# Moving five start-up operations of a fused attention and two-layer-pair MLP kernel from VectorE and ScalarE to GpSimd

## The diff under test

In the first step, the second unit's query-key product and its diagonal, and the decayed keys of the second, third and fourth unit, are made by POOL. DVE keeps all of the first unit, all scans and all decayed queries. ACT keeps the diagonals of the first and third unit. POOL's queue is now: product and keys of unit 1, product and keys of unit 2, diagonal of unit 1, product and keys of unit 3, diagonal of unit 3. DVE's next backward scan waits, as before, for the semaphore of the keys made with the scan before it, which POOL now raises.

```diff
--- before.py
+++ after.py
@@ -582,12 +582,19 @@
             def first_products(b):
                 rk, w, v = firsts[b]
                 pool.wait_ge(first_rk_loaded[b], 16)
-                pool.wait_ge(own_full, b - 1)
-                if b == 2:
-                    pool.wait_ge(back_done, b + 1)
-                else:
-                    pool.wait_ge(rt_done, b)
+                pool.wait_ge(prod_done, b)
+                if b > 1:
+                    pool.wait_ge(own_full, b - 1)
                 nc.gpsimd.tensor_tensor(rk_prods[b % 2], rk[:, 0], rk[:, 1], ALU.mult).then_inc(prod_done, 1)
+                pool.wait_ge(prod_done, b + 1)
+                pool.wait_ge(back_done, b + 1)
+                nc.gpsimd.tensor_tensor(first_kt[b], rk[:, 1], segs(back)[:, :, 1:SEG], ALU.mult).then_inc(kt_done, 1)
+
+            def first_diagonal(b):
+                pool.wait_ge(own_done, b + 1)
+                nc.gpsimd.affine_select(out=a_sets[1], in_=own.unsqueeze(2).to_broadcast([P, H, C]),
+                                        compare_op=ALU.is_equal, fill=0.0, base=0, pattern=[[0, H], [1, C]],
+                                        channel_multiplier=-1).then_inc(diag_done, 1)
 
             def decayed_keys(b, a, c):
                 m = b % 2
@@ -642,14 +649,12 @@
                 old_diagonal_read(b, a, c)
                 own_diagonal(b, a, c)
 
-            for b in range(2, B):
-                first_products(b)
+            first_products(1)
+            first_products(2)
+            first_diagonal(1)
+            first_products(3)
             pool.wait_ge(y_full, 2)
-            pool.wait_ge(own_done, B)
-            pool.wait_ge(rt_done, B)
-            nc.gpsimd.affine_select(out=a_sets[1], in_=own.unsqueeze(2).to_broadcast([P, H, C]),
-                                    compare_op=ALU.is_equal, fill=0.0, base=0, pattern=[[0, H], [1, C]],
-                                    channel_multiplier=-1).then_inc(diag_done, 1)
+            first_diagonal(3)
             for b in range(B):
                 unit(b, 0)
             with pool.Fori(1, LAST) as c:
@@ -866,7 +871,6 @@
             first_own(1)
             first_keys_kept(1)
             first_middle_kept(1)
-            first_diagonal(1)
             xhi(0, 0, 0, first_x[0])
             first_state(1)
             first_own(2)
@@ -1051,12 +1055,9 @@
                 if b == 0:
                     dve.wait_ge(first_keys_loaded, 16)
                     nc.vector.tensor_tensor(first_kt[b], rk[:, 1], segs(back)[:, :, 1:SEG], ALU.mult).then_inc(kt_done, 1)
-                if b < 2:
                     dve.wait_ge(first_rk_loaded[b], 16)
                     nc.vector.tensor_tensor(rk_prods[b], rk[:, 0], rk[:, 1], ALU.mult).then_inc(prod_done, 1)
                 dve.wait_ge(prod_done, b + 1)
-                if b > 0:
-                    nc.vector.tensor_tensor(first_kt[b], rk[:, 1], segs(back)[:, :, 1:SEG], ALU.mult).then_inc(kt_done, 1)
                 dve.wait_ge(fwd_done, b + 1)
                 nc.vector.tensor_tensor(rk[:, 0], rk[:, 0], segs(fwd[:, :])[:, :, 0:C], ALU.mult).then_inc(rt_done, 1)
```

## The program it belongs to

```
state = 0
for t in range(S):                       # B, H, S, D = 4, 8, 768, 48
    cur = einsum('bhd,bhe->bhde', u[None] * kt, vt)
    y[:, :, t] = einsum('bhd,bhde->bhe', rt, state + cur)
    state = wt[:, :, :, None] * state + einsum('bhd,bhe->bhde', kt, vt)
x = y as (3072 tokens, 384)
h = x @ w_in;  x = (h * clip(h + 3, 0, 6) / 6) @ w_out       # 384 -> 2048 -> 384
h = x @ w_in2; x = (h * sigmoid(h)) @ w_out2                 # 384 -> 2048 -> 384
```

## Where the time went without the edit

| what | before |
|---|---|
| time, median of 3 runs | 872.69 us (872.61 to 873.93) |
| the profiled execution: time, span | 872.7 us, 871.0 us |
| PE busy | 861.3 us (99%) |
| DVE busy | 579.5 us (67%) |
| ACT busy | 338.8 us (39%) |
| POOL busy | 224.7 us (26%) |
| chain that ended last, by engine | PE 94%; DVE 4%; ACT 1% |

### Profiler output for the unedited kernel

One profiled execution on the slowest core, in us unless ns is written; L12 is line 12 of the kernel. 1 busy time (PEld: TensorE's weight loads), 2 busy tenths in 40 slices (PEclk: granted clock), 3 DMA queues, 4 the chain that ended last, 5 costly groups with the idle time before them and its releaser, 6 DMA issues.

```text
span 871.0 us, 14880 instructions
## 1 busy us (share of the span) xinstructions
PE 861.3 (99%) x5731; PEld 705.7 (81%) x5731; DVE 579.5 (67%) x930; ACT 338.8 (39%) x572; POOL 224.7 (26%) x252
## 2 busy tenths in 40 slices
PE   9999999999999999999999999999999999999996
PEld 7888888888888888888887887888788888788885
DVE  8898678766676776554456685756775557655555
ACT  6743232333333233333345544336333335333331
POOL 2253335323352323232660410306030006000000
PEclk9999999999999999999999999999999999999999
DMA  9656444534352443310322120100500000200002
GB/s 273 186 149 166 96 132 119 120 84 121 86 129 61 144 99 78 96 50 1 146 73 85 60 73 1 73 0 1 144 2 0 1 1 1 73 1 1 1 0 73
DMA packets 76332, 65.31 MB, mean 75 GB/s; under 512 B 49040, under 2 KB 65264, under 8 KB 76272
## 3 DMA queue, kind: packets, MB, share of 16 engines
q1 hardware_dynamic: 74352, 59.38, 25.2%
q10 hardware_dynamic: 1920, 5.11, 1.6%
HBM read 50.85 MB, written 13.63 MB: 74 GB/s over the span
## 4 chain that ended last, share of the span: by engine, by line
PE 94%; DVE 4%; ACT 1%; issue 0%; POOL 0%; DVEq 0%; ACTq 0%; POOLq 0%
PE bank L1292 8%; PE bank L1273 8%; PE bank L1293 7%; PE bank L1296 7%; PE bank L1274 7%; PE bank L1275 7%; PE bank L1537 7%; PE bank L1538 7%; PE bank L1536 6%; PE bank L1515 6%; PE bank L1517 6%; PE bank L1516 6%; PE bank L1330 2%; PE bank L1349 2%; PE bank L1360 2%; PE bank L1388 1%
## 5 line engine op out<-in xcount | busy, mean ns | idle before, releaser
L734 ACT CAST g_hi<-g 128x512 fp32r<-128x512 f32 x190 | 118.2, 622 | 246.0 <-PE bank L1296 110.1
L993 DVE TENSOR_TENSOR g_lo<-g,g_hi 128x512 fp32r<-128x512 f32 x190 | 153.1, 807 | 90.2 <-ACT g_hi L734 89.8
L988 DVE SCALAR_TENSOR_TENSOR g<-g,bank 128x512 f32<-128x512 f32 x96 | 66.0, 687 | 108.0 <-ACT g L726 107.0
L726 ACT ACTIVATE g<-bank,half 128x512 f32<-128x512 f32 x96 | 66.2, 689 | 131.9 <-PE bank L1275 131.2
L1292 PE MATMUL bank<-g_hi,w_hi 128*128 128x512 f32 x288 | 113.1, 393 | 0.3 <-DVE g_lo L993 0.3
L1293 PE MATMUL bank<-g_lo,w_hi 128*128 128x512 f32 x288 | 112.1, 389 | 0.0
L1296 PE MATMUL bank<-g_hi,w_lo 128*128 128x512 f32 x288 | 112.1, 389 | 0.0
L1273 PE MATMUL bank<-x_hi,w_hi 128*128 128x512 f32 (+1 forms) x282 | 111.8, 396 | 0.1
L1274 PE MATMUL bank<-x_lo,w_hi 128*128 128x512 f32 (+1 forms) x282 | 110.0, 390 | 0.0
L1275 PE MATMUL bank<-x_hi,w_lo 128*128 128x512 f32 (+1 forms) x282 | 109.8, 389 | 0.0
L1537 PE MATMUL bank<-g_lo,w_hi 128*128 128x512 f32 x279 | 108.8, 390 | 0.0
(11 more groups left out here) (199 smaller groups left out, 1477.4 us busy)
## 6 DMA issues: line engine op xcount, KB each, us to landing
x<-w SPq DMA_DIRECT2D x15, 768.0 KB, 4.5
unit_in<-rk_fm SPq DMA_DIRECT2D x21, 448.0 KB, 4.8
unit_in<-rkv_tm SPq DMA_DIRECT2D x20, 288.0 KB, 4.9
unit_in<-rkv_tm SPq DMA_DIRECT2D x40, 144.0 KB, 4.7
unit_in<-w_fm SPq DMA_DIRECT2D x22, 226.2 KB, 4.6
x_saved<-x ACTq DMA_DIRECT2D x6, 768.0 KB, 5.4
x<-x_saved SPq DMA_DIRECT2D x6, 768.0 KB, 5.8
out<-x SPq DMA_DIRECT2D x22, 192.0 KB, 3.2
```

The costliest lines, as they stand in the source:

```text
L734: nc.scalar.copy(g_hi[:, p, :], g[:, p, :]).then_inc(ghi_done, 1)
L993: nc.vector.tensor_tensor(g_lo[:, p, :], g[:, p, :], g_hi[:, p, :].bitcast(f32), ALU.subtract).then_inc(glo_done, 1)
```

## A guess before measuring

The prediction took PE's own work to bound the start before the first MLP matmul; DVE's and ACT's savings become idle time, so the path changes by 0 us, give or take 0.3: 872.7 us, range 872.0 to 873.5 us.

## Timing with the edit

The kernel now needs 0.59% more time.

| what | before | after |
|---|---|---|
| time, median of 5 runs | 872.67 us (872.11 to 873.93) | 877.89 us (876.54 to 878.68) |
| the profiled execution: time, span | 872.7 us, 871.0 us | 878.68 us, 877.0 us |
| mean granted TensorE clock | 0.998 | 0.991 (0.994 to 0.996 in the other four) |
| DVE busy | 579.5 us | 576.8 us |
| ACT busy | 338.8 us | 336.9 us |

The change makes the kernel slower, by a ratio of 1.0059 (95% interval 1.0047 to 1.007), 5.2 us. The busy time of DVE and ACT fell by 2.7 and 1.9 us. The time did not.

The account below looks back on a forecast made before the run.

Parts of the forecast that it names:

- PE's own work sets the pace of the start: Before the first MLP matmul at 27.38 us: from 7 us PE's gaps are 0.2 to 0.3 us, ended by no other engine.
- DVE and ACT have time to spare there: First 27 us: DVE loses 2.7 us of work and ACT 2.45 us, and this gain turns into idle time.
- the second unit's keys end between 10.3 and 13.0 us: Second unit on POOL: product starts between 7.1 and 10.4 us, ends by 8.4 to 11.7 us, then the keys follow.
- the late case: Second unit's keys on POOL ending at 13.0 us, still ahead of PE's turn at 13.09 us.
- 1.29 us for each POOL multiply: POOL gains four multiplies of about 1.29 us and a diagonal of 1.09 us, some 6.3 us, within 8.88 us idle.
- its keys were to end at 15.5 us at worst: Third unit's keys on POOL: end at about 14.2 us, at worst 15.5, against PE's turn at 17.65 us.
- the sum on the path is 0 us, give or take 0.3: Start of the kernel: what DVE and ACT gain becomes idle time, so the path changes by 0 us, give or take 0.3.
- DVE comes 0.6 to 1.2 us earlier through its scans: DVE's scans in the start end 0.6 to 1.2 us earlier, with no gain since PE doesn't wait for DVE there.
- PE doesn't wait for DVE: At DVE's scans in the start PE doesn't wait for DVE; the fourth unit's mask waits for PE's scores until 24.6 us.
- slower, up to 874.7 us: Strongest way to a slower time: DVE's next scan waits for POOL's slower multiply; the start grows by about 2 us.
- slower by over 0.2%: Outcome class for the whole kernel's time, chance 0.04, against 0.93 for within 0.2% and 0.03 for faster.
- The price of 2 us: Growth of the start if three steps of 1.3 us, DVE's scans waiting for POOL's multiplies, pass their slack.

Follow-up runs that it names:

- the changed waits alone: Kernel before, no work moved; POOL's third and fourth products wait for the product before and the sums of two units back: 872.96 us, ratio 1.0011.
- the change with the old waits: The whole change, POOL's third product again held until its unit's backward scan, the fourth until the third's decayed queries: 877.47 us, ratio 1.0059.

## Afterwards

### Why the prediction was wrong

Forecast were 872.7 us, 872.0 to 873.5 us; the kernel took 877.89 us.

Main cause: GpSimd and VectorE can't read SBUF at the same time in these operations, so the work moved to POOL ran in turns with DVE and not beside it, and came late for TensorE. Measured by themselves, a DVE scan of 1.22 us beside a POOL multiply of 1.26 us takes 2.10 us, a DVE multiply of 0.69 us takes 1.63 us. In the changed kernel POOL's product and keys of the second unit took 1.81 and 1.69 us, and PE stood idle for 0.67 us. After that its granted clock was at the lower of its two levels, 1.2 in place of 2.4 GHz, for most of the time to 28 us, and PE's own work up to the first MLP matmul took 20.1 us in place of 14.3 us: 5.9 us of the 6.2 us that were lost there in the profiled execution. Where the clock stays up the same exclusion costs by another way: DVE's scans of the third unit take over 2.0 us in place of 1.23 us, and PE waits for DVE.

Point by point:

- That PE's own work sets the pace of the start, and that DVE and ACT have time to spare there: right for the kernel before. With only the keys of the third and fourth unit moved to POOL the time was the same (872.65 us), so there was room. The mistake was to take the room for larger than it was.
- That the second unit's keys end between 10.3 and 13.0 us and PE turns them at 13.09 us, so that "even the late case just holds": this is the step that failed. It used 1.29 us for each POOL multiply, a duration from a place where DVE was at a masked copy out of PSUM, a kind of DVE work that POOL doesn't collide with (0.73 us beside a POOL multiply and 0.72 us alone). Beside DVE's scan and multiply the two took 1.81 and 1.69 us. They began at 9.7 us, when the load had landed and 0.7 us ahead of the late case, and yet ended at 13.28 us, 0.3 us behind it; with two times 1.29 us they would have ended at about 12.4 us (an estimate). PE came at 12.75 us, a third of a us earlier than in the kernel before, which the forecast didn't allow for either, and was idle for 0.67 us. For the third unit it was the same: its keys were to end at 15.5 us at worst and ended at 16.9 us.
- That a wait of some tenths would cost some tenths ("the sum on the path is 0 us, give or take 0.3"): the unspoken half of the same step. With the second unit's product and keys alone moved, executions with a mean clock of 0.998 or more took 872.8 to 873.8 us, and those with 0.992 or less took 877.1 to 882.9 us; the median was 875.91 us in one measurement and 877.16 us in another. Putting 0.7 us of idle time into the kernel before, with nothing moved, gave 872.9 to 874.0 us at full clock and 877.5 to 879.2 us in five of twelve executions. The clock was at 1.00 through the start of the kernel before, and the forecast put a fall of it at nothing.
- That DVE comes 0.6 to 1.2 us earlier through its scans: the sign was wrong. DVE's next backward scan waits for POOL's keys and began 1.1 us later, the scans were stretched by 0.9 to 1.0 us each, and the queries of the third unit ended at 20.7 us instead of 17.3 us. What was taken from DVE, four multiplies that held it for about 0.6 us each (2.4 us), was less than what POOL took back by shutting it out: 3.6 us on three scans and one multiply, beside the 1.1 us twice in which DVE waited for POOL's results. That PE doesn't wait for DVE was right for the profiled execution of the change, but only because PE was slowed itself.
- That it would be slower, up to 874.7 us, if POOL's slower multiplies used up the slack: the chain from POOL's keys to DVE's next scan was named rightly, and slower by over 0.2% was given 4% of the chances. That the two engines shut each other out makes it the normal case. The price of 2 us was too small even at full clock, where 3.9 us were measured, and it left out the clock.

How the 5.2 us divide: the waits and the clock don't simply add. At full clock PE waits for DVE and POOL: an execution of the change with two more filler matmuls (whose results nobody reads) in it, at a clock of 0.999, took 876.3 us, 3.9 us more than the kernel before. With the clock down PE is slow enough to come later than DVE, and most of those waits vanish behind its own work, as in the profiled execution of the change. All five executions of the change itself had a lowered clock (876.54 us at 0.996, 878.68 us at 0.991), so how much of its 5.2 us the clock and the waits make in each of the four without a profile is not shown. By parts: with the second unit's product and keys given back to DVE the rest of the change costs 1.8 us (874.28 us); the second unit's part alone costs 3.5 and 4.8 us in two measurements. The diagonal alone, the keys of the third and fourth unit alone, and the changed waits alone cost 0.3, 0.3 and 0.5 us. Each is near or within the 0.7 us of room of the third unit.

That the exclusion, and not POOL's own pace, makes the second unit late was shown by a wait: with DVE's decayed queries of that unit held until POOL's keys were done, the key multiply took 1.19 us in place of 1.69 us, the clock stayed at 0.997 or more in all 11 executions and the time went from 877.16 to 873.61 us. In the whole change the same wait gave 878.39 us: the third unit's collisions stay, and in its trace PE still waited 0.84 us ahead of the second unit, as the load had landed 0.8 us later. What stays open is which execution loses its clock: the same kernel, with the same idle time put in, kept it in some and lost it in others, and no run here tells what decides.

### What to carry to other kernels

Before work goes from VectorE to GpSimd, look at what VectorE does at that moment. Beside VectorE operations that read two SBUF tiles, the two engines take turns, and a moved operation that reads SBUF costs VectorE most of its time on GpSimd (0.7 to 1.0 us for 0.6 us saved here). Beside a masked copy out of PSUM (0.73 us) or a multiply with one operand in PSUM (0.69 us) it cost nothing. Take the duration of a moved operation from a row with the same neighbour, not from any row.

A stretch in which TensorE is 100% busy with small margins is fragile: 0.7 us of idle time cost 5 to 7 us through the clock in five of twelve executions. Compare the granted clock of the executions before the timelines, since a slowed TensorE hides the waits that it would have at full clock, and keep a filler matmul unless many executions without it hold the clock.

### What the runs showed that was not expected

- Whether the clock falls differs from execution to execution of one kernel: 0.7 us of idle time cost 0.4 to 1.6 us in four of twelve executions, 1.9 to 2.3 us in three and 5 to 7 us in five. The change with two more fillers kept a granted clock of 1.00 while PE was idle for 3.4 of 14 us. The kernel before fell too, to 0.992 or 0.994 in 3 of 120 executions (875.4 to 877.0 us), and once took 883.2 us at 0.998, which stays unexplained. Taking out two groups of filler matmuls, 1.1 us of PE's work, gained 0.4 us when the clock held and lost 0.8 to 5 us when it didn't.
- The Trainium skill, "TensorE: Matmul & The Clock Gate", section "Part 1: The HAM clock gate (the "warmup" mystery)", names two states of the array's clock, 1.2 GHz idle and 2.4 GHz busy. The trace agrees on the two levels: granted 1.00 before, and 0.50 from 14 to 26 us in the change, and 1.09 against 2.01 us for the same 16 score matmuls.
- POOL's diagonal reads 8 words in each partition and writes 1024, and still holds DVE up by 0.7 us of its 1.09 us (scans of 1.93 us beside it, 1.22 us alone).
- The load of the second unit's queries and keys, issued at 4.24 us in each, landed at 9.3 to 10.5 us in different executions. A chain that begins with a load has that spread on it: where it landed at 10.5 us, in the change with the old waits, PE waited 0.99 us for POOL's product and 0.80 us more for its keys.
